# First-sequence decays loaded once and range-tested in place, attention outputs taken by a minimum and a maximum, and identity matmuls in TensorE's early waits

**Trace summary.** How to read it: one execution, slowest core, us unless ns; L and a number is a source line. 1 busy time by engine, 2 the same in 40 slices (tenths; PEclk the granted TensorE clock), 3 DMA queues, 4 the chain that set the end, 5 groups by cost and what they waited for, 6 DMA issues and landing times.

```text
span 430.9 us, 6785 instructions
## 1 busy us (share of the span) xinstructions
PE 404.4 (94%) x2618; PEld 387.7 (90%) x2618; DVE 207.2 (48%) x414; ACT 109.3 (25%) x214; POOL 164.7 (38%) x172
## 2 busy tenths in 40 slices
PE   2499997998999999999999999999999999999997
PEld 1378886887988999989999999999999999999997
DVE  4355899888678764533264373634123113212311
ACT  2551244345431110216700121233013003101300
POOL 2462849653338752616869998000000000000000
PEclk9999999999999999999999999999999999999999
DMA  8995454445343100200112241000100010010001
GB/s 230 241 201 98 99 124 99 88 109 114 78 105 91 39 2 0 59 16 2 38 38 73 75 124 60 0 2 0 38 18 2 20 37 0 2 38 18 0 20 37
DMA packets 61168, 26.20 MB, mean 61 GB/s; under 512 B 51152, under 2 KB 59216, under 8 KB 61136
## 3 DMA queue, kind: packets, MB, share of 16 engines
q1 hardware_dynamic: 61136, 25.76, 24.9%
HBM read 23.40 MB, written 2.36 MB: 60 GB/s over the span
## 4 chain that ended last, share of the span: by engine, by line
PE 85%; DVE 7%; issue 3%; DMA 2%; SPq 1%; ACT 1%; POOL 0%; DVEq 0%
PE bank L977 23%; PE bank L979 22%; PE bank L978 22%; PE bank L1062 5%; PE bank L1025 3%; PE bank L991 3%; PE bank L1058 2%; DMA wn<-in_w 2%; PE bank L1095 2%; PE bank L1032 1%; DVE am L790 1%; PE bank L1113 1%; PE bank L1043 1%; DVE suf L757 1%; DVE pre L766 1%
## 5 line engine op out<-in xcount | busy, mean ns | idle before, releaser
L677 ACT ACTIVATE ha_hi<-bank 128x384 fp32r<-128x384 f32 x48 | 23.6, 492 | 113.1 <-PE bank L979 113.1
L900 DVE SCALAR_TENSOR_TENSOR ha_lo<-bank,ha_hi 128x384 fp32r<-128x384 f32 x48 | 26.8, 558 | 50.2 <-ACT ha_hi L677 50.2
L977 PE MATMUL bank<-c_hi,ha_lo 128*128 128x384 f32 x144 | 48.2, 335 | 0.0
L979 PE MATMUL bank<-c_hi,ha_hi 128*128 128x384 f32 x144 | 48.1, 334 | 0.0
L979 PE MATMUL bank<-u2T_hi,c_hi 128*128 128x384 f32 x144 | 48.1, 334 | 0.0
L978 PE MATMUL bank<-c_lo,ha_hi 128*128 128x384 f32 x144 | 48.1, 334 | 0.0
L977 PE MATMUL bank<-u2T_hi,c_lo 128*128 128x384 f32 x144 | 48.1, 334 | 0.0
L978 PE MATMUL bank<-u2T_lo,c_hi 128*128 128x384 f32 x144 | 48.1, 334 | 0.0
L905 DVE TENSOR_TENSOR x<-bank,x 128x384 f32<-128x384 f32 x12 | 6.7, 558 | 65.3 <-PE bank L979 65.3
L977 PE MATMUL bank<-sg_hi,z_lo 128*128 128x384 f32 x96 | 32.7, 341 | 1.6 <-issue 0.9
L979 PE MATMUL bank<-sg_hi,z_hi 128*128 128x384 f32 x96 | 32.1, 335 | 0.0
(11 more groups left out here) (131 smaller groups left out, 924.4 us busy)
## 6 DMA issues: line engine op xcount, KB each, us to landing
raw<-in_moe_w_ch SPq DMA_DIRECT2D x12, 384.0 KB, 3.1
wn<-in_w SPq DMA_DIRECT2D x12, 192.0 KB, 4.1
kc<-in_k SPq DMA_DIRECT2D x12, 192.0 KB, 3.3
rc<-in_r SPq DMA_DIRECT2D x12, 192.0 KB, 3.8
check_w<-in_w SPq DMA_DIRECT2D x2, 1152.0 KB, 8.6
vn<-in_v SPq DMA_DIRECT2D x12, 192.0 KB, 2.9
raw<-in_moe_w_sg SPq DMA_DIRECT2D x6, 384.0 KB, 4.1
out<-x SPq DMA_DIRECT2D x12, 192.0 KB, 1.9
```

Of the source, the lines that this page charges most:

```text
L677: sc.activation(ha[0][:, i, :], bank[:, 0:HALF], ACT.Relu).then_inc(act_out, 1)
L900: ve.scalar_tensor_tensor(ha[1][:, i, :], bank[:, 0:HALF], 0.0, ha[0][:, i, :].bitcast(F32), ALU.max, ALU.subtract).then_inc(dve_out, 1)
L977: te.matmul(dst, left[1], right[0], start=first, stop=False)
L979: return te.matmul(dst, left[0], right[0], start=False, stop=last)
```

**Timings so far.**

| what | value |
|---|---|
| time, median of 3 runs | 436.18 us (434.42 to 436.39) |
| the profiled execution's own time | 432.56 us |
| its span in the profile | 430.9 us |
| TensorE matmul busy | 404.4 us (94%) |
| VectorE busy | 207.2 us (48%) |
| GpSimd busy | 164.7 us (38%) |
| ScalarE busy | 109.3 us (25%) |
| chain that ended last | PE 85%, DVE 7%, issue 3%, DMA 2% |

**Computes.**

```python
for t in range(S):                                   # attention, per batch b and head h
    cur = einsum('bhd,bhe->bhde', u[None] * kt, vt)
    y[:, :, t] = einsum('bhd,bhde->bhe', rt, state + cur)
    state = wt[:, :, :, None] * state + einsum('bhd,bhe->bhde', kt, vt)
x = y as (B, S, 384)
h = gelu(x @ w_in); u, v = halves of h              # gated layer, d_ff 1024
v_n = layernorm(v) * g_ln
x = x + (u * (w_sg @ v_n + b_sg)) @ w_out
h = relu(x^T @ w_tok1) @ w_tok2; u = x + h^T         # token and channel mixer
out = u + relu(u @ w_ch1) @ w_ch2
```

**Modification.** The decays of the first sequence go to tiles of their own (`wz`, six chunks) and are tested there; only the second sequence is still loaded again for the test. There are 10 test operations instead of 8, at other places of ScalarE's order. The order of the first loads changes. x is filled with -1.7e38 by GpSimd at the start; the result is written as `max(min(y, m), x)`, where m is 1.7e38 when all decays are in range and -1.7e38 when not. GpSimd takes `scale_r(0)` before `diagonal_products(0)`; its branch has the normal case as the side that falls through, and the general path with a second copy of the rest of GpSimd's program as the other. `x_tile(0)` and `x_tile(1)` and the first product of the gated layer move back within chunk 2. TensorE multiplies the identity by itself (`keep_busy`) in its waits of chunks 0 to 2, and turns w of chunk 1 after the scores of chunk 0, not before.

```diff
--- before.py
+++ after.py
...
-CHECKS = 8
+CHECKS = 10
+BIG = 1.7e38
...
@@ -55,7 +56,7 @@
 
 
 SLOT = {
-    (2, 1): [("xT", 0, 0), ("xT", 0, 1)],
+    (2, 2): [("xT", 0, 0), ("xT", 0, 1)],
     (3, 0): [("v", 0, 0)], (3, 1): [("xT", 0, 2)], (3, 2): [("v", 0, 1)],
     (4, 0): [("v", 0, 2)], (4, 1): [("xT", 0, 3)], (4, 2): [("u", 0, 0), ("wsg", 0, 0), ("wsg", 0, 1)],
     (5, 0): [("v", 0, 3)], (5, 1): [("xT", 0, 4)], (5, 2): [("u", 0, 2), ("wsg", 0, 2), ("wsg", 0, 3)],
...
@@ -175,13 +177,11 @@
     cmask = put("cmask", [PART, PART])
     ones = put("ones", [PART, PART])
     dg = put("dg", [PART, H])
-    acc = put("acc", [PART, CHECKS])
-    okf = put("okf", [PART, CHECKS])
-    oks = put("oks", [PART, 1])
     oki = put("oki", [PART, 1], I32)
-    okm = put("okm", [PART, 1], I32)
-    w_low = put("w_low", [PART, 1])
-    w_high = put("w_high", [PART, 1])
+    ok = put("ok", [PART, 2 * CHECKS + 5])
+    acc, okf, oks = ok[:, 0:CHECKS], ok[:, CHECKS:2 * CHECKS], ok[:, 2 * CHECKS:2 * CHECKS + 1]
+    okm, w_low, w_high = (ok[:, 2 * CHECKS + 1:2 * CHECKS + 3], ok[:, 2 * CHECKS + 3:2 * CHECKS + 4],
+                          ok[:, 2 * CHECKS + 4:2 * CHECKS + 5])
...
@@ -262,6 +263,15 @@
         def wait_ring(eng, sems, n):
             eng.wait_ge(sems[n % len(sems)], 16 * (n // len(sems) + 1))
 
+        def w_tile(n):
+            return wz[:, n, :, :] if n < NC else wn[:, n % WR, :, :]
+
+        def wait_w(eng, n):
+            if n < NC:
+                eng.wait_ge(wz_in[n], 16)
+            else:
+                wait_ring(eng, w_in_, n - NC)
+
         def raw_source(name, i):
             if name == "w_in":
                 return w_in.rearrange("(a p) n -> p a n", p=PART)[:, :, 256 * i:256 * i + 256]
@@ -317,9 +327,9 @@
                 return t[n // NC, :, PART * c:PART * c + PART, :].rearrange("h p d -> p h d")
 
             def load_w(n):
-                if n >= WR:
+                if n >= NC + WR:
                     sp.wait_ge(wt_done, n - WR + 1)
-                sp.dma_start(wn[:, n % WR, :, 0:D], rows(w, n)).then_inc(w_in_[n % WR], 16)
+                sp.dma_start(w_tile(n)[:, :, 0:D], rows(w, n)).then_inc(wz_in[n] if n < NC else w_in_[n % WR], 16)
 
...
@@ -357,30 +363,36 @@
             load_w(0)
             load_k(0)
             load_r(0)
-            load_check(0)
-            load_check(1)
+            load_w(1)
+            load_v(0)
+            load_r(1)
+            load_k(1)
+            for n in range(2, NC):
+                load_w(n)
+            sp.dma_start(check_w[:, :].rearrange("p (h x) -> p h x", h=H),
+                         w[1].rearrange("h (p j) d -> p h (j d)", j=PJ)).then_inc(check_in, 16)
             sp.dma_start(ub[:, :], u.rearrange("(a h) d -> a (h d)", a=1).to_broadcast([PART, C])).then_inc(ub_in, 16)
-            load_v(0)
-            load_w(1)
-            load_k(1)
-            load_r(1)
             load_raw(0)
+            load_v(1)
             load_raw(1)
-            load_w(2)
-            load_v(1)
+            load_k(2)
+            load_r(2)
             load_raw(2)
-            sp.dma_start(bsg[:, :], b_sg.rearrange("(a n) -> a n", a=1).to_broadcast([PART, S])).then_inc(bsg_in, 16)
-            sp.dma_start(gln[:, :], g_ln.rearrange("(a p) -> p a", p=PART)).then_inc(gln_in, 16)
+            load_v(2)
             later = {1: [3], 2: [4], 3: [5], 4: [6], 5: [7], 6: [8], 7: [9, 10], 8: [11], 9: [12], 10: [13], 11: [14]}
-            for n in range(NCH):
+            for n in range(1, NCH):
                 if n + 2 < NCH:
                     load_k(n + 2)
                     load_r(n + 2)
                     load_v(n + 2)
-                if n + 3 < NCH:
-                    load_w(n + 3)
+                if NC <= n + 4 < NCH:
+                    load_w(n + 4)
                 for i in later.get(n, []):
                     load_raw(i)
+                if n == 1:
+                    sp.dma_start(bsg[:, :], b_sg.rearrange("(a n) -> a n", a=1).to_broadcast([PART, S])
+                                 ).then_inc(bsg_in, 16)
+                    sp.dma_start(gln[:, :], g_ln.rearrange("(a p) -> p a", p=PART)).then_inc(gln_in, 16)
             for n in range(15, len(PIECES)):
                 load_raw(n)
             for q in range(4):
@@ -463,7 +475,6 @@
 
             gp.memset(ident[:, :], 0.0).then_inc(consts0, 1)
             gp.memset(cmask[:, :], 1.0).then_inc(consts0, 1)
-            gp.memset(wn[:, :, :, D:HP].rearrange("p a h d -> p (a h) d"), 1.0).then_inc(consts, 1)
             gp.memset(kc_[:, :, :, D:HP].rearrange("p a h d -> p (a h) d"), 0.0).then_inc(consts, 1)
             gp.memset(rc[:, :, :, D:HP].rearrange("p a h d -> p (a h) d"), 0.0).then_inc(consts, 1)
             pool.wait_ge(consts0, 2)
@@ -472,6 +483,9 @@
 
             gp.affine_select(out=cmask[:, :], in_=cmask[:, :], compare_op=ALU.is_gt, fill=0.0, base=0,
                              pattern=[[1, PART]], channel_multiplier=-1).then_inc(consts, 1)
+            for b in range(B):
+                gp.memset(x[:, b, :, :].rearrange("p c n -> p (c n)"), -BIG).then_inc(preset, 1)
+            gp.memset(wn[:, :, :, D:HP].rearrange("p a h d -> p (a h) d"), 1.0).then_inc(preset, 1)
...
@@ -549,51 +563,70 @@
                 gp.tensor_tensor(gt[1][:, dt, at_], src, gt[0][:, dt, at_].bitcast(F32), ALU.subtract
                                  ).then_inc(g_split, 1)
 
-            diagonal_products(0)
-            scale_r(0)
-            for n in range(NCH):
+            early = {0: [("w_in", 2)], 1: [("w_in", 3)], 2: [("w_in", 0)], 3: [("w_in", 1)], 8: [("w_out", 0)],
+                     9: [("w_out", 1)]}
+
+            def chunk(n):
+
+                if n + 1 < NCH:
+                    diagonal_products(n + 1)
+                    scale_r(n + 1)
+                diagonal_v(n)
                 for s in range(3):
                     for kind, b, i in slot_jobs(n - 1, s):
                         if kind == "v":
                             z_low(b, i)
-                diagonal_v(n)
-                if n + 1 < NCH:
-                    diagonal_products(n + 1)
-                    scale_r(n + 1)
-                if n == 1:
-                    pool.wait_ge(ok_counted, 1)
-                    n_ok = pool.value_load(oki[0:1, 0:1])
-                    with pool.If(n_ok < PART * CHECKS):
-                        general_path(pool, gp)
-                    gp.tensor_copy(flag[:, :], nhalf[:, :]).then_inc(flagged, 1)
+
+            def chunk_products(n):
+
                 for s in range(3):
                     for kind, b, i in slot_jobs(n, s):
                         if kind == "v":
                             rstd_tile(b, i)
                         elif kind == "sg":
                             split_gated(b, i)
-                early = {0: [("w_in", 2)], 1: [("w_in", 3)], 2: [("w_in", 0)], 3: [("w_in", 1)], 8: [("w_out", 0)],
-                         9: [("w_out", 1)]}
                 for piece in early.get(n, []):
                     split_piece(*piece)
-            split_gated(0, 7)
-            split_piece("tok1", 0)
-            split_piece("tok1", 1)
-            for tc in range(NC):
-                rstd_tile(1, tc)
-                if tc:
-                    z_low(1, tc - 1)
-            z_low(1, NC - 1)
-            split_piece("tok2", 0)
-            split_piece("tok2", 1)
-            for i in range(8):
-                split_gated(1, i)
-                if i % 2:
-                    split_piece("ch1", i // 2)
-            split_piece("ch1", 4)
-            split_piece("ch1", 5)
-            for i in range(6):
-                split_piece("ch2", i)
+
+            def rest():
+
+                gp.tensor_copy(flag[:, :], nhalf[:, :]).then_inc(flagged, 1)
+                chunk_products(1)
+                for n in range(2, NCH):
+                    chunk(n)
+                    chunk_products(n)
...
+            scale_r(0)
+            diagonal_products(0)
+            chunk(0)
+            chunk_products(0)
+            chunk(1)
+            pool.wait_ge(ok_counted, 1)
+            pool.wait_ge(preset, 3)
+            n_ok = pool.value_load(oki[0:1, 0:1])
+            with pool.If(n_ok > PART * CHECKS - 1):
+                rest()
+            with pool.Else():
+                general_path(pool, gp)
+                rest()
 
 
         @block.scalar
@@ -625,17 +658,23 @@
 
             def check_range(i):
 
-                b, side, half = i // 4, i // 2 % 2, i % 2
-                act.wait_ge(check_in[b], 16)
                 if i == 0:
                     act.wait_ge(v_consts, V_CONSTS)
                 else:
                     act.wait_ge(checked, i)
-                src = check_w[:, b, RAW // 2 * half:RAW // 2 * (half + 1)]
-                if side == 0:
-                    ins = sc.activation(junk[:, :], src, ACT.Relu, bias=w_low[:, :], scale=-1.0, accum_out=acc[:, i:i + 1])
+                if i < NC:
+                    c = 2 * (i // 2)
```

(143 more changed lines are left out.)

**Outcome.** New time over old: 1.026, so slower.

The change makes the kernel slower: 445.06 us (median of 10 runs, 441.70 to 449.79) against 435.38 us (10 runs, 429.34 to 438.46). The ratio is 1.026, with a 95% interval of 1.020 to 1.033. The profiled execution took 448.66 us (span 447.2 us), and three of the ten timed runs took as long, so the 16 us between the two traces are more than the 10 us between the medians.

What follows compares the result with a forecast made beforehand. The prediction took the kernel as bound by TensorE (404.4 of 430.9 us busy), with the change acting on the start. Its terms, 7 + 4 + 2, sum to 13 us saved, so 423 us, range 417 to 430.

Steps and rivals of the forecast that it cites:

- part of it used up by waits for u: Early chunks: the 3 to 5 us expected from a raised clock, lessened by waits for u, tests and identity products.
- the second term: Chunks of 13.6 and 11.55 us: identity products raise TensorE's clock before chunk 1, chunks then take 9 to 11 us; 3 to 5 us.
- "7 us" for the start: Start: with w turned later and r scaled first, chunk 0's scores start near 10 us instead of 17.2; about 7 us.
- "4 us" for the clock: Chunks from 28.76 to 53.90 us: identity products raise the clock before chunk 1; 3 to 5 us, summed as 4.
- "2 us" for the branch and the minimum: Mostly chunk 2, some dense chunks after: no branch wait, faster minimum and maximum; 2 to 3 us, summed as 2.
- The strongest way to the other side: Chunk 1 and branch: tests, identity products and slow loading of GpSimd's doubled program lose the early 7 us; 439 us.

**Why the prediction was wrong.**

**The outcome and its cause.** I forecast 423 us (417 to 430) and gave slower a chance of 0.03; the kernel went from 435.4 to 445.1 us. The forecast counted what the change takes away and never asked what two moves in it delay. One is the load of u (192 KB, broadcast), now issued at 13.15 us instead of 4.90; with that load alone put ahead of the later decays the changed kernel took 435.1 us, 10.0 us less. The other is the order of GpSimd within a chunk, with the base product and the low halves of z now behind the scaling of r; with that order alone put back it took 434.3 us, 10.7 us less. With both put back (the repaired kernel, below) it took 425.0 us, 20.0 us less and 1.8% below the kernel before (interval of the ratio 0.974 to 0.990). These two are the whole loss.

**The step that failed first: "part of it used up by waits for u".** I saw that u would be needed by GpSimd and took its lateness for a small part of the second term. It landed at 20.7 us, and VectorE paid more than GpSimd: in program order its reduction of chunk 0's products stands in front of chunk 1's scans and chunk 0's masks, so it idled 11.96 us. Chunk 0 grew from 11.5 to 22.0 us. A wait was priced on the engine that waits first, and not followed to what stands behind it in the next engine's queue. GpSimd alone would have held chunk 1 too, though less: with its product with u ending at 21.80 us, two products of 1.00 us and a scaling of 1.27 us, the scaling for chunk 1 ends at about 25.1 us (an estimate from these rows), and its scores started at 32.82 us. No run changed VectorE's order alone. In the kernel before the same wait existed (GpSimd 6.99 us for u, VectorE 6.32 us), hidden beside a longer one for w, so taking the longer one away could not give more than the shorter one allowed.

**The step that was missing: the order of GpSimd.** I read the new order as GpSimd's scaling coming sooner, and put no price on what moved behind it. I also took TensorE as the limit from about 60 us on, though it was busy only 7 tenths of the slice from 65 to 75 us of the kernel before: that stretch lies in chunk 4, where VectorE was busy 3.90 of 4 us (68 to 72 us) and TensorE 2.75. VectorE's state product reads two SBUF operands. In the changed kernel it began while GpSimd was scaling and ended 0.22 us after the last of four GpSimd instructions that followed without a gap: 3.79 us instead of 0.36 to 1.20. One wait more for GpSimd in each chunk, until that product is done, with the order kept and u early, took the kernel to 422.8 us and the product to 0.54 us; the new order alone in the kernel before took it from 435.4 to 445.0 us. Since the base product and the low halves come no earlier with that wait, their lateness is not what cost. The page SBUF — State Buffer of the Trainium skill, in its section Who interferes with whom, says that a VectorE instruction with two SBUF inputs contends with a GpSimd instruction that reads SBUF, calls the ports that the two engines share an exclusive lock, and lets the order of issue decide who blocks. This trace agrees (the state product began 0.95 us after the scaling and lost), and shows more: the blocked instruction did not always get its turn where one GpSimd instruction ended and the next began, and in that chunk only after all four.

**The clock made each loss larger.** TensorE stood idle for 9.65 us in chunk 0 and 3.21 us in chunk 4, and the granted clock fell to 0.50 with both; it stayed there from 24 to 36 us and from 84 to 96 us, so that the output products of chunk 4 took 5.1 us instead of 2.7. The page TensorE: Matmul & The Clock Gate of the Trainium skill describes such a return to the lower level after idle time in its part on HAM oscillation; the rows here agree. But the clock is a consequence: with the order put back alone it stayed at 1.00 from 64 us on, with no other edit.

**"7 us" for the start was right.** The first scores start at 10.87 us instead of 17.16, 6.3 us earlier, and in the repaired kernel this lead, with 1.2 us more, lasts to the end (span 423.4 against 430.9 us). That the start's gain reaches the end whole was right as well, once nothing took it back.

**"4 us" for the clock was wrong.** The identity products did not make chunk 1 faster: its sixteen scores take 2.08 us in the repaired kernel, at the lower level. Without the identity products the repaired kernel took 426.3 us against 425.0 with them, intervals overlapping. The chunks are no shorter than before where the clock was to help: chunk 0 lasts 11.8 us in the repaired kernel against 11.5, chunk 2 11.9 against 11.55. I had taken the lower clock of the first 50 us as the limit there, without asking what keeps the clock up through the chunk.

**"2 us" for the branch and the minimum was about right in size.** GpSimd's 5.83 us at the branch became a wait of 1.51 us for the count of decays in range, VectorE's 3.13 us for the flag are gone, and chunk 1 is 1.8 us shorter in the repaired kernel (11.75 against 13.59 us). That this gain is the branch's is argued and not tested alone. The chunks after it, with products of the gated layer between them, gained nothing: the writing of x takes a median of 0.62 us in the changed kernel and 0.97 us in the repaired one instead of 1.12, but up to 1.84 us, as the copy did (1.88 us), since it too has two SBUF operands and waits beside GpSimd. So my 423 us, 2 us under the repaired kernel's 425.0, agreed with it partly by luck: the clock term of 4 us is absent, the other terms gave a little more than their 9 us, and the repairs aren't part of the change.

**The range.** The strongest way to the other side that I named (tests holding ScalarE, identity products pushing real ones back, a slow doubled program, 439 us) is none of the two that happened, and the time lay beyond even that. A change with several moves of order needed a chance of slower well above 0.03.

**What to carry to other kernels.**

When a load is moved back to let others through, find each engine whose queue holds an instruction that needs it, and ask what stands behind that instruction in the same queue: here a reduction of 0.55 us held back scans that didn't need u, and u's late load cost 10 us. When GpSimd's instructions are reordered, look at which VectorE instructions with two SBUF operands fall beside an unbroken row of them, and let GpSimd wait for such a one if it is on the path: a wait in each chunk, 2.9 us in all, was worth 12 us here (435.1 to 422.8 us). An early gain is only as long as the second longest wait allows, so read that one too.

**What the runs showed of the hardware.**

- A VectorE product with two SBUF operands (112x192) took 0.36 us beside an idle GpSimd and up to 1.35 us with GpSimd's order as before. With the new order, in the changed kernel, it got in between the scaling and the base product in two of ten chunks (1.14 us at 39.33 us, 0.83 us at 65.10 us, with the base product taking 0.94 and 0.96 us instead of 0.83). In seven it came after the base product (1.71 us at 108.96 us, with the next GpSimd instruction taking 1.47 us instead of 1.26), and in the chunk with two low halves of z only after all four, in all three kernels with the new order and no wait (3.79, 3.79 and 3.80 us). Why it was passed over in some places and let in at others stays open.
- The granted clock reads 1.00 in the kernel before for the first 50 us, where sixteen score matmuls took 2.08 us, and 1.16 us from 53.83 us on. Ahead of the first change of level that the trace records, the level is to be read from a matmul's duration.
- Without the identity products the sixteen scores of chunk 0 still took 1.24 us at 10.18 us, after twelve transposes and an idle time. In the kernel before they took 2.08 us at 17.16 us, after 8.56 us idle.
